# Attention values and sums of exponentials as separate 64-column products on quarters of the array

## The diff under test

Each value product is issued as two products of 64 stationary columns, one for either half of the old block. Their outputs go to the same halves of the partitions as before, but the bank is chosen so that the weighted values of both heads meet in bank 0 and the sums of both heads in bank 1. The reciprocal then reads bank 1 directly, over all 128 partitions; the copies of the sums and the wait for them go. As the reciprocals now lie on the other half of the partitions, the multiplication reads them from there. A wait on the pair before (`norm_done`) is put ahead of the reciprocal.

```diff
-                    last = nc.tensor.matmul(value_banks(g)[:, h, 0:SEQ], v_one[rows, g % NV, first:first + P],
-                                            prob[rows, a % NP, n, :], start=(c == 0 and not crossed),
-                                            stop=(c == CH - 1))
+                    for part in range(2):
+
+                        to = slice(part * HEAD_DIM, (part + 1) * HEAD_DIM)
+                        last = nc.tensor.matmul(value_banks(g)[to, (h + part + 1) % 2, 0:SEQ],
+                                                v_one[rows, g % NV, first + part * HEAD_DIM:first + (part + 1) * HEAD_DIM],
+                                                prob[rows, a % NP, n, :], start=(c == 0 and not crossed),
+                                                stop=(c == CH - 1))
...
-                for h in range(2):
-                    nc.vector.tensor_copy(sums[pv_rows[h], :],
-                                          value_banks(g)[sum_rows[h], h, 0:SEQ]).then_inc(sums_done, 1)
-                dve.wait_ge(sums_done, 2 * g + 2)
-                nc.vector.reciprocal(inv[:, :], sums[:, :]).then_inc(inv_done, 1)
+                if g > 0:
+                    dve.wait_ge(norm_done, g)
+                nc.vector.reciprocal(inv[:, :], value_banks(g)[:, 1, 0:SEQ]).then_inc(inv_done, 1)
...
-                                                   value_banks(g)[pv_rows[h], h, 0:SEQ],
-                                                   inv[pv_rows[h], :], ALU.mult)
+                                                   value_banks(g)[pv_rows[h], 0, 0:SEQ],
+                                                   inv[sum_rows[h], :], ALU.mult)
```

## The program it belongs to

```python
scores = cap * np.tanh(q @ k.T / np.sqrt(64) / cap)         # 4 batches x 12 heads, 448 tokens, 64 wide
scores = scores - np.max(scores, axis=-1, keepdims=True)
attn = np.exp(scores)
attn = attn / (np.sum(attn, axis=-1, keepdims=True) + 1e-09)
x = attn @ v                                                # then heads side by side: 1792 x 768
h = np.maximum(np.maximum(x @ w1, x @ w2), x @ w3)          # 768 -> 768
x2 = h @ w_out                                              # 768 -> 768
out = (silu(x2 @ w_gate) * (x2 @ w_val)) @ w_out2           # 768 -> 1536 -> 768
```

## The kernel as it stood

| what | before |
|---|---|
| time, median of 2 runs | 972.59 us |
| profiled execution: time, span | 972.71 us, 970.9 us |
| PE busy | 965.1 us (99%) |
| DVE busy | 718.2 us (74%) |
| ACT busy | 531.0 us (55%) |
| value products L796 | 672 records, mean 537 ns, 138.6 us busy |
| chain that ended last | PE 99%; L872 79%, L796 13%, L783 5%, L777 2% |

### One profiled run, no edit

One profiled execution on the slowest core, in us unless ns is written; L12 is line 12 of the kernel. 1 busy time (PEld: TensorE's weight loads), 2 busy tenths in 40 slices (PEclk: granted clock), 3 DMA queues, 4 the chain that ended last, 5 costly groups with the idle time before them and its releaser, 6 DMA issues.

```text
span 970.9 us, 14738 instructions
## 1 busy us (share of the span) xinstructions
PE 965.1 (99%) x4956; PEld 824.8 (85%) x4956; DVE 718.2 (74%) x927; ACT 531.0 (55%) x950; POOL 651.1 (67%) x604
## 2 busy tenths in 40 slices
PE   8999999999999999999999999999999999999998
PEld 4555555579999999999999999999999999999997
DVE  5999999955765898883378886646589788238884
ACT  7999999934442555544344464434355544345540
POOL 2577779999997677656556497555487664656651
PEclk9999999999999999999999999999999999999999
DMA  8889999988565324336434985334343433643455
GB/s 259 262 281 294 302 304 326 315 285 297 167 215 171 109 81 137 107 97 197 145 110 110 331 264 158 106 108 112 98 115 98 122 107 92 203 144 109 111 155 172
DMA packets 125946, 174.20 MB, mean 179 GB/s; under 512 B 14256, under 2 KB 122800, under 8 KB 125872
## 3 DMA queue, kind: packets, MB, share of 16 engines
q1 hardware_dynamic: 125728, 173.14, 57.7%
q10 hardware_dynamic: 144, 0.11, 0.0%
HBM read 133.79 MB, written 39.42 MB: 178 GB/s over the span
## 4 chain that ended last, share of the span: by engine, by line
PE 99%; ACT 0%; DMA 0%; DVE 0%; issue 0%; DVEq 0%; ACTq 0%
PE acc L872 79%; PE acc L796 13%; PE acc L783 5%; PE acc L777 2%; DMA qk_raw<-qk_in 0%; ACT prob L925 0%; ACT prob L922 0%; PE acc L765 0%; DVE acc L1239 0%; DVE sig L1155 0%; DVE u L1246 0%; DVE sig L1250 0%; DVEq L228 0%; DVEq L1248 0%; ACTq L918 0%
## 5 line engine op out<-in xcount | busy, mean ns | idle before, releaser
L709 POOL TENSOR_TENSOR w_lo<-whole,w_hi 128x384 fp32r<-128x384 f32 x420 | 463.3, 1125 | 240.8 <-ACT w_hi L930 240.5
L872 PE MATMUL acc<-a_hi,w_hi 128*128 128x448 f32 x882 | 322.2, 365 | 0.0
L872 PE MATMUL acc<-a_hi,w_lo 128*128 128x448 f32 x882 | 322.1, 365 | 0.0
L872 PE MATMUL acc<-a_lo,w_hi 128*128 128x448 f32 x882 | 322.1, 365 | 0.0
L930 ACT ACTIVATE w_hi<-whole 128x384 fp32r<-128x384 f32 x420 | 201.9, 516 | 77.9 <-DMA whole<-w_in 42.0
L872 PEld LDWEIGHTS acc<-a_hi,w_hi 128*128 128x128 f32 x882 | 165.6, 188 | 13.8 <-issue 0.7
L872 PEld LDWEIGHTS acc<-a_hi,w_lo 128*128 128x128 f32 x882 | 165.6, 188 | 13.1
L872 PEld LDWEIGHTS acc<-a_lo,w_hi 128*128 128x128 f32 x882 | 165.6, 188 | 13.1
L943 ACT ACTIVATE b_hi<-b_whole 128x448 fp32r<-128x448 f32 x126 | 70.3, 574 | 146.8 <-DVE b_whole L1149 66.4
L796 PE MATMUL acc<-prob,v_one 64*128 64x448 f32 x672 | 138.6, 537 | 1.1 <-ACT prob L925 1.1
L872 PE MATMUL acc<-b_lo,w_hi 128*128 128x448 f32 x378 | 138.1, 365 | 0.0
(11 more groups left out here) (68 smaller groups left out, 1012.8 us busy)
## 6 DMA issues: line engine op xcount, KB each, us to landing
whole<-s_store SPq DMA_DIRECT2D x240, 192.0 KB, 2.4
whole<-w_in SPq DMA_DIRECT2D x180, 192.0 KB, 2.4
raw_w<-w_in SPq DMA_DIRECT2D x24, 768.0 KB, 6.8
s_store<-raw_w SPq DMA_DIRECT2D x24, 768.0 KB, 7.5
qk_raw<-qk_in SPq DMA_DIRECT2D x23, 480.0 KB, 6.4
part_store<-sig SPq DMA_DIRECT2D x24, 224.0 KB, 3.0
sig<-part_store SPq DMA_DIRECT2D x24, 224.0 KB, 3.6
out<-sig SPq DMA_DIRECT2D x23, 224.0 KB, 2.8
```

The lines of the kernel that those rows point to most:

```text
L709: nc.gpsimd.tensor_tensor(w_lo[:, n % RING, :], whole[:, n % RING, :], w_hi[:, n % RING, :].bitcast(F32), ALU.subtract).then_inc(w_lo_done, 1)
L872: last = nc.tensor.matmul(bank(q, BANK_OF[i]), w[:, n % RING, cols], m[:, i, c, :], start=(i < 4 and c == 0 and t == 0), stop=(c == KCH - ...
```

## Timing with the edit

The kernel now needs 2.2% more time.

| what | after |
|---|---|
| time, median | 993.11 us; ratio to before 1.0219, interval 1.0199 to 1.0240 |
| profiled execution: time, span | 993.27 us, 991.5 us |
| PE busy | 986.1 us (99%) |
| DVE busy | 683.3 us (69%) |
| value products L799 | 1344 records, mean 547 ns |

The kernel became 20.4 us slower. Attention carries all of it: the last value product starts at 221.6 us where it started at 201.0 us.

A forecast was written before the change was run, and what follows sets the result against it. Prediction: TensorE bounds attention; VectorE's saving and the split products themselves add nothing, and five more shape changes per pair at 0.2 us over 24 pairs add 24 us, giving 996 us, range 971 to 1,100 us.

The forecast's parts named there:

- TensorE bounds attention: In attention, TensorE's pieces follow without a gap; a pair of heads needs 5.25 us of value products in about 8.06 us.
- VectorE's saving is worth nothing: Two copies of 622 ns per pair, 29.9 us in all, go from VectorE beside TensorE; counted as nothing, reciprocal unchanged.
- Four products of 64 columns pass in the time of two of 128: Value products: four of 64 columns pass in 0.375 us, so a pair's products still cost 5.25 us.
- the rival by which column halves on the same rows don't run side by side: Value products would take 10.5 us a pair, +126 us, about 1,099 us; no chance of its own given.
- Changes of shape cost: Between scores and values on TensorE: about 0.2 us a change, seven per pair instead of two, +24 us in all.
- The way to the other side: Four value products run at once and score-value shape changes are free; time stays 973 us; no chance of its own given.

## Review

### Why the prediction was right

**The main cause.** The change made the kernel 20.4 us slower (972.7 to 993.1 us) because the array now changes its shape between scores and values, five times more for each pair of heads, and each change holds TensorE for about 0.18 us. The period of a pair grew from 8.07 to 8.96 us, five times 0.18 us; 23 such periods make 20.5 us, as the value products of the last of the 24 pairs have almost no score products between them. TensorE sets the pace of attention without a gap, so all of it shows in the end time; TensorE's busy time rose by 986.1 - 965.1 = 21.0 us.

**TensorE bounds attention: held.** In the trace of the changed kernel its products again follow without a gap, pair after pair. VectorE lost 35 us of work (718.2 to 683.3 us), and ahead of its reciprocal it waits 59.4 us for TensorE, where its copies had waited 4.5 us.

**VectorE's saving is worth nothing: held.** With the split products alone, and VectorE's copies put back, the kernel took 993.07 us, the same as the whole change. The reciprocal took 2956 ns from PSUM and 2953 ns from SBUF.

**Four products of 64 columns pass in the time of two of 128: held.** A piece (a run of products between two of the other kind) of 24 records took 2.42 us where 12 took 2.25 us; the rival by which column halves on the same rows don't run side by side (about 1,099 us) falls. Where score pieces had the same shape, 16 split records took 1.50 us, the time of 8 whole ones before.

**Changes of shape cost: held, sized a little too high.** I had taken 0.2 us for one, times 5 for each of 24 pairs, 24 us in all, from the longer score pieces around the 128-row chunk in the kernel before. Score pieces indeed grew by 0.20 us (0.60 to 0.80), but value pieces only by 0.17 (2.25 to 2.42, 1.50 to 1.67). Sum of a pair: 0.17 + 0.21 + 0.17 + 0.20 + 0.16 = 0.91 us rather than 1.0, and the last pair has fewer changes; hence 993 and not 996 us. The range up to 1,100 us was wide enough for almost any loss. Whether the change is slower by over 2%, to which I gave 0.60, isn't settled: the ratio is 1.0219, but its interval begins at 1.0199.

**Shown apart from its rivals.** With only 8 of a pair's 14 value products split, chosen so that the shape changes three times more per pair than before, the kernel took 984.78 us; with as many split, but eight more changes, 1006.46 us. So the number of split products doesn't make the cost, nor the number of pieces that hold some: three, five and eight more changes lengthened the period of a pair by 0.53, 0.89 and 1.45 us, about 0.18 us each. And with all value products split, giving the score products the values' shape as well (both from bfloat16 scores) brought the period of a pair from 8.44 to 7.77 us and ended the last value piece 12 us earlier. The way to the other side that I had named, that the change between two shapes with the same split of the rows is free, is refuted by the trace of the changed kernel: each score piece on 64 rows behind a split value piece took 0.80 us, where it had taken 0.60 us.

The Trainium skill, page "TensorEngine Tiling (Array Packing)", section "Key Properties", says that changing the tiling mode, not just the tile, drains TensorE, and that tiles operate independently. The traces here agree with both (a score piece of 0.60 us takes 0.80 us once the value products beside it have another shape; 16 split records pass in the time of 8 whole ones), and give the price of the first: about 0.18 us for one change.

### What to carry to other kernels

Before products are cut into smaller tiles of the array, write down the order of shapes on TensorE and count where the shape changes; a change on a TensorE that never waits costs its full price, here 0.18 us, whatever the tiles save elsewhere. Here smaller tiles cost nothing where neighbours in the order shared a shape. And work taken off an engine that ends no wait on the path buys only idle time, as the 29.9 us of copies did here: read the chain before counting its busy share.

### What the runs showed of the hardware that I had not expected

The price of a change of shape depends on the number format beside it: around score products from the reduced 32-bit form a score piece grew from 0.60 to 0.80 us, around those from bfloat16 from 0.57 to 0.67 us. Why was not tried. Twice the instructions cost TensorE nothing even at the faster pace: four weight loads and four products of 64 columns from bfloat16 passed every 0.19 us.
